# Counting routing digits twelve tiles at a time with 128 stationary columns

## The chip, the cores and the metric

The program runs on one core of one Trainium2 chip. The metric is the device time in microseconds (us) of one execution. The core has TensorE (PE in the profile, with its weight loads shown as PEld), VectorE (DVE), ScalarE (ACT), GpSimd (POOL) and SyncE (SP), which run side by side and are tied together by semaphores only.

## What is computed

The reference chains three stages over 4 x 768 = 3072 tokens of width 512: a linear attention with decay, a mixture of 8 experts (each expert takes at most 3072 / 8 = 384 tokens, the free pair of token and expert with the highest logit first), and one more two-layer network with ELU that all tokens go through.

```python
logits = x @ w_gate
order = np.argsort(-logits.flatten())
for idx in order:
    tok, e = int(idx) // E, int(idx) % E
    if assigned[tok] >= 0 or counts[e] >= cap:
        continue
    assigned[tok] = e
    counts[e] += 1
...
h = np.maximum(x[mask] @ w1[e], 0.0)
out[mask] = h @ w2[e]
...
h = x @ w_in
g = np.where(h > 0.0, h, np.exp(np.minimum(h, 0.0)) - 1.0)
return g @ w_out
```

## The kernel before

Attention and gate logits come first (up to about 147 us). Then the work goes in eight **slots**, one for each expert in the order in which experts fill up. A slot takes the 384 tokens of its expert through both networks, which need nothing from other tokens: 24 **steps** i = 0 to 23 (8 for the expert's hidden tiles, 16 for the second network's). Step i has an `up` part (12 matmuls with 384 moving columns, lines 559 to 561) that makes a tile of hidden values, and a `down` part (12 matmuls with 384 columns at lines 573 to 575 in the first eight steps, 9 with 512 columns at lines 583 to 585 later) that uses the tile two steps later. All of these multiply 128 x 128 stationary operands in three passes of a high and a low part.

While slot j is computed, the **routing** of slot j+1 is found on the side: the expert that fills first, and the value of its last token, by a radix search over a 32-bit key in 8 digits. One digit takes four moves between the engines:

- `mask` (DVE, line 907): for every token of the 24 tiles of 128 and each of 15 digit values, whether its key reaches it, in bf16.
- `count_wide` (PE, line 505): counts tokens by tile and expert. `stand` (128 tokens x 24 tiles x 8 experts, bf16) is the stationary operand, `mask` the moving one. Four tiles at a time: 32 stationary columns (4 tiles x 8 experts) by 60 moving ones (4 tiles x 15 values), 6 matmuls that add up in one place of bank 6. Only the blocks in which a tile meets itself count.
- `pred_wide` (DVE, lines 932 to 936): `own` keeps these blocks (a product with the constant `tile_of`), a reduction sums over tiles, and `tally_e` sets the 32 rows' tallies apart by expert.
- `spread_wide` (PE, line 511): a matmul with a matrix of ones, 32 rows by 128 columns, sums the tally over rows and hands it to all 128 partitions (120 moving columns).
- `pick_wide` (DVE, lines 943 to 945, then 907): takes the digit and makes the next mask.

Such a stop of PE between two parts of the main work is called a visit here. Digits 0 to 5 have a count visit before `up` of steps 2 to 7 and a spread visit after it; digit 6 lies around the last `down` parts of the first network; the count of digit 7 comes after `up` of step 9 and its spread after step 10. After step 11 comes `totals` (line 516), which needs the result of digit 7. The order is written out by hand for each engine. DVE works between these moves on the main path: the low part of the hidden tile (lines 1066, or 1057 and 1062), the low part of expert weights (`split_a`, line 1043). ACT makes the high parts (lines 654, 730, 736 to 740), POOL the low part of the `down` weights (line 1241). Slots 0 to 6 carry the digits of the next slot (7 x 8 = 56 wide digits). Slot 7 carries none; the routing of slot 0 is done ahead of the slots by another, narrow form (lines 492 and 497).

Visits of PE in the same loop that use all 128 rows and 128 columns: `totals` (line 516), `bases` (lines 520 and 521), the index groups (line 529) and the transposes of the gathered rows (line 540).

Of the kernel before, what the change touches and what calls it, by code (L numbers as in the profile page):

```python
# [18 lines left out]
BF16 = mybir.dt.bfloat16  # L19
F16 = mybir.dt.float16  # L20
I32 = mybir.dt.int32
U32 = mybir.dt.uint32
ALU = mybir.AluOpType
# [3 lines left out]
P = 128  # L27
DIGITS = 8
NT = 15
# [5 lines left out]
def shape_tables(B, H, S, D, E):  # L35

    tiles = B * S // P
    gamma = 1.0 - 2.0 ** (-5.0 - np.arange(H, dtype=np.float64))
    s = np.arange(P)
    scale = 1.0 / np.sqrt(D)  # L40
    lag = s[None, :] - s[:, None]
    by_half = np.r_[0:H:2, 1:H:2]
    decay = np.where(lag[:, None, :] >= 0, gamma[None, :, None] ** np.maximum(lag, 0)[:, None, :], 0.0) * scale
    head = 2 * np.arange(H // 2)[None, :] + (s[:, None] >= D)
    q_decay = gamma[head][:, :, None] ** (s[None, None, :] + 1.0) * scale
    k_decay = gamma[None, :] ** (P - 1.0 - s[:, None])
    s_decay = gamma[head] ** P
    ones = np.ones((P, 1))
    parts = {
        "ident": np.eye(P),  # L50
        "digit": ones * np.arange(1, NT + 1)[None, :],
        "prio": ones * (E - np.arange(E))[None, :],
        "eidx": ones * np.arange(E)[None, :],
        "token": (np.arange(tiles)[None, :] * P + s[:, None] - tiles * P // 2),
        "iota": ones * (s[None, :] + 1),
        "lower": (s[:, None] < s[None, :]) * 1.0,

        "tile_of": (s[:, None] // E == np.arange(4)[None, :]) * 1.0,
        "expert_of": (s[:, None] % E == np.arange(E)[None, :]) * 1.0,

        "decay": decay[:, by_half].reshape(P, -1),
        "q_decay": q_decay.reshape(P, -1),
        "k_decay": k_decay.reshape(P, -1),
        "s_decay": s_decay.reshape(P, -1),
    }
    cols, at = {}, 0
    for name, a in parts.items():
        cols[name] = (at, at + a.shape[1])
        at += a.shape[1]
    return np.concatenate(list(parts.values()), axis=1).astype(np.float32), cols  # L70


class Chain:
# [5 lines left out]
    def link(self, ins):  # L79
        ins.then_inc(self.sem, 1)  # L80
        self.n += 1
        self.eng.wait_ge(self.sem, self.base + self.n)
# [12 lines left out]
def build(nc, dims, qk, kv, w_gate, w1, w2, w_in, w_out, consts, out, cols):  # L95
    B, H, S, D = dims
    DM, E = w_gate.shape
# [3 lines left out]
    TILES = N // P  # L101
# [7 lines left out]
    STEPS = N1 + N2  # L109
    TPG = TILES // GROUPS  # L110
    HALF = TILES // 2
    QUAD = 4
    assert CPB - 2 == N2 // B and D == 64 and H * D == DM == 512 and N1 == 8 and N2 == 16 and TB == 3 and TILES % 2 == 0

    x_rows = nc.dram_tensor("x_rows", [N, DM], F32, kind="Internal").ap()
# [1 line left out]
    with ExitStack() as ctx:  # L117
        def sb(name, shape, dt=F32):
            return ctx.enter_context(nc.sbuf_tensor("sb_" + name, shape, dt))
# [4 lines left out]
        bank = [ctx.enter_context(nc.psum_tensor(f"bank{i}", [P, 512], F32)) for i in range(8)]  # L124
# [6 lines left out]
        def const(name):  # L131
            a, b = cols[name]
            return cst[:, a:b]
# [47 lines left out]
        best = sb("best", [P, TILES])  # L181
        pick3 = sb("pick3", [P, TILES, E])
        pick1 = sb("pick1", [P, TILES])
        stand = sb("stand", [P, TILES, E], BF16)
        free = sb("free", [P, TILES])
        key_s = sb("key_s", [P, TILES], I32)
        key = sb("key", [P, TILES], I32)
# [3 lines left out]
        rest = sb("rest", [P, TILES])  # L191
        mask = sb("mask", [P, TILES, NT], BF16)
        full = sb("full", [E, NT], BF16)
        own = sb("own", [QUAD * E, QUAD, NT])
        tally_e = sb("tally_e", [QUAD * E, E, NT], F16)
        ones_h = sb("ones_h", [QUAD * E, P], F16)
        most = sb("most", [P, NT])
        n_ok = sb("n_ok", [P, NT])
        n_digit = sb("n_digit", [P, 1])
# [6 lines left out]
        closing = sb("closing", [P, E])  # L206
# [66 lines left out]

            eng.sem_inc(passed, 1)  # L274

        COUNTS = slice(128, 128 + QUAD * NT)
        SUMS = slice(320, 320 + E * NT)
        TALLY = slice(448, 448 + NT)

# [106 lines left out]
        def _(pe):  # L386
            mm = nc.tensor.matmul
# [112 lines left out]

            def count_wide(n):
                pe.wait_ge(mask_ok, n + 1)
                for z in range(0, TILES, QUAD):
                    tiles = slice(z, z + QUAD)
                    last = mm(bank[6][0:QUAD * E, COUNTS], stand[:, tiles, :].rearrange("p c e -> p (c e)"),
                              mask[:, tiles, :].rearrange("p c t -> p (c t)"), start=(z == 0), stop=(z == TILES - QUAD))
                last.then_inc(cnt_done, 1)

            def spread_wide(n):
# [80 lines left out]
            def slot(j, more):  # L590

                g, n = j * STEPS, (j + 1) * DIGITS
                for i in range(2, N1):
                    if more:
                        count_wide(n + i - 2)
                    up(g + i, i, j)
                    if more:
                        spread_wide(n + i - 2)
                    down(g + i - 2, i - 2, i % 2, j)
                if more:  # L600
                    count_wide(n + 6)
# [183 lines left out]
        def _(dve):  # L785
            vec = nc.vector
            chain = Chain(dve, dve_ok)
            link = chain.link

            def bc_e(a):  # L790

                return a.unsqueeze(2).broadcast_to([P, a.shape[1], E])

            def row_e(a, ts=slice(0, TILES)):

                return a.unsqueeze(1).broadcast_to([P, ts.stop - ts.start, E])
# [71 lines left out]

            vec.memset(ones_b[:, :], 1.0)
            vec.memset(ones_h[:, :], 1.0)  # L870
            vec.memset(free[:, :], 1.0)
            vec.tensor_copy(iota_first, const("iota").unsqueeze(2).broadcast_to([P, P, TPG]))
            link(vec.tensor_copy(lower_b[:, :], const("lower")))
# [55 lines left out]
            def pred_wide(n):  # L929

                dve.wait_ge(cnt_done, n + 1)
                link(vec.tensor_tensor(own[:, :, :], bank[6][0:QUAD * E, COUNTS].rearrange("p (c t) -> p c t", c=QUAD),
                                       const("tile_of")[0:QUAD * E, :].unsqueeze(2).broadcast_to([QUAD * E, QUAD, NT]), ALU.mult))
                tally = bank[6][0:QUAD * E, TALLY]
                link(vec.tensor_reduce(tally, own[:, :, :].rearrange("p c t -> p t c"), AX, ALU.add))
                vec.tensor_tensor(tally_e[:, :, :], tally.unsqueeze(1).broadcast_to([QUAD * E, E, NT]),
                                  const("expert_of")[0:QUAD * E, :].unsqueeze(2).broadcast_to([QUAD * E, E, NT]),
                                  ALU.mult).then_inc(full_ok, 1)

            def pick_wide(n, again=True):  # L940
# [11 lines left out]

            def finish_a1(s):

                link(vec.scalar_tensor_tensor(out=pick3[:, :, :], in0=bc_e(rest[:, :]), scalar=0.0, in1=stand[:, :, :],
                                              op0=ALU.is_ge, op1=ALU.mult))
                link(vec.tensor_reduce(cnt_e[:, :], pick3[:, :, :].rearrange("p t e -> p e t"), AX, ALU.add))
                vec.tensor_copy(cnt_eb[:, :], cnt_e[:, :]).then_inc(cnte_ok, 1)
# [10 lines left out]
                vec.tensor_copy(e_int[:, :], e_val[:, :]).then_inc(e_ok, 1)  # L969

            def finish_a3(s):
                link(vec.tensor_tensor(pick3[:, :, :], stand[:, :, :], row_e(closing[:, :]), ALU.mult))
                link(vec.tensor_reduce(member[:, :], pick3[:, :, :], AX, ALU.add))
                vec.scalar_tensor_tensor(out=above[:, :], in0=rest[:, :], scalar=0.0, in1=member[:, :], op0=ALU.is_gt, op1=ALU.mult)
                link(vec.scalar_tensor_tensor(out=tied[:, :], in0=rest[:, :], scalar=0.0, in1=member[:, :], op0=ALU.is_equal, op1=ALU.mult))
                vec.tensor_tensor_scan(run_above[:, :], above[:, :], zeros[:, :], 0.0, ALU.add, ALU.add)
                link(vec.tensor_tensor_scan(run_tied[:, :], tied[:, :], zeros[:, :], 0.0, ALU.add, ALU.add))
                vec.tensor_copy(row_tot[:, 0:1], run_above[:, TILES - 1:TILES])
                vec.tensor_copy(row_tot[:, 1:2], run_tied[:, TILES - 1:TILES]).then_inc(row_ok, 1)
# [91 lines left out]
            def slot(j, more):  # L1071
                g, elu, n = j * STEPS, j * N2, (j + 1) * DIGITS
                for i in range(2, N1):
                    d = i - 2

                    def before(d=d):
                        pred_wide(n + d)

                    def beside(d=d):
                        pick_wide(n + d, again=(d != DIGITS // 2 - 1))  # L1080
                        if d == DIGITS // 2 - 1:
                            to_low_half()
                            masks()
                    step(g + i, i, None, j, **({"before": before, "beside": beside} if more else {}))
                if more:
                    pred_wide(n + 6)
# [53 lines left out]
            for half_key in range(2):  # L1140
# [7 lines left out]
                if half_key == 0:  # L1148
                    to_low_half()
                    masks_by_halves()  # L1150
            finish_a1(0)
            finish_a2(0)
            finish_a3(0)
            finish_b(0)
            finish_b2(0)
# [144 lines left out]
```

## Time and profile before

| | us |
|---|---|
| median of 3 runs | 1048.31 |
| lowest and highest | 1048.07, 1048.54 |
| the profiled execution | 1048.63 |
| its span from first to last instruction | 1046.8 |
| PE busy in the span | 1005.2 (96%) |
| DVE busy | 630.9 (60%) |
| ACT busy | 505.5 (48%) |
| POOL busy | 389.7 (37%) |

The profiled execution took 1.8 us more than its span, and 0.3 us more than the median. A row of the timeline has the start in us from the start of the span, the duration in us, the engine, the line of the kernel, the operation, the tiles out<-in, the shapes and how many such instructions are merged in the row; in brackets the idle time of the engine before it, and what ended that. Matmul ends are modelled and overlap the next matmul, so what a matmul costs is read from the starts of its neighbours. A shape 128*32 128x60 is a stationary operand of 128 rows and 32 columns with 60 moving columns.

### The profile page before, as it was taken

To read this page: it belongs to the slowest core of one execution; us is meant where nothing else is said; L and a number is where in the kernel's file an instruction comes from. 1 tells how busy PE (TensorE), PEld (TensorE's weight loads), DVE (VectorE), ACT (ScalarE), POOL (GpSimd) and SP (SyncE) were. 2 spreads that over 40 slices of the span, in tenths; PEclk is the share of its full clock that TensorE was granted. 3 is DMA by queue.
4 is the path that set the end of the run, shared out by engine and by line. 5 is a ranking of instruction groups with operands and counts; after the bars stand their busy time and mean duration, and the time that the engine had idled before them with its cause. 6 is when DMAs were issued, how large, how long until landed. Compare 5 with 4: busy or idle time off the path is not lost. (4 is left out here: it accounts for less than half of the span.)

```text
span 1046.8 us, 19670 instructions
## 1 busy us (share of the span) xinstructions
PE 1005.2 (96%) x6876; PEld 884.1 (84%) x6876; DVE 630.9 (60%) x1624; ACT 505.5 (48%) x1025; POOL 389.7 (37%) x316
## 2 busy tenths in 40 slices
PE   8999639999999999999999999999999999999996
PEld 6888537888888888889888988888888888899995
DVE  5777666577556755676557655765567556852321
ACT  3555303365526563556345644555365526563653
POOL 5777303134422433243423342344234422434233
PEclk9999859999999999999999999999999999999998
DMA  8999723041002300050004100410031001300000
GB/s 315 327 327 334 271 80 111 2 157 35 31 0 78 112 0 30 2 188 0 30 0 160 30 30 0 160 30 30 0 137 53 20 10 54 137 0 31 1 1 31
DMA packets 32757, 87.53 MB, mean 84 GB/s; under 512 B 3280, under 2 KB 3408, under 8 KB 32720
## 3 DMA queue, kind: packets, MB, share of 16 engines
q1 hardware_dynamic: 25424, 68.16, 18.5%
q0 software_dynamic: 3840, 12.59, 3.7%
q10 hardware_dynamic: 3456, 6.29, 1.6%
q8 instruction: 24, 0.39, 0.1%
q14 instruction: 13, 0.11, 0.0%
HBM read 74.44 MB, written 12.58 MB: 83 GB/s over the span
## 5 line engine op out<-in xcount | busy, mean ns | idle before, releaser
L559 PE MATMUL bank<-sb_yTh,sb_w_in_h 128*128 128x384 f32 x512 | 177.1, 346 | 0.0
L1241 POOL TENSOR_TENSOR sb_wb0l<-sb_w_out_raw,sb_wb0h 128x512 fp32r<-128x512 f32 x64 | 89.8, 1403 | 222.6 <-ACT sb_wb0h L654 222.6
L561 PE MATMUL bank<-sb_yTh,sb_w_in_l 128*128 128x384 f32 x512 | 172.2, 336 | 0.0
L560 PE MATMUL bank<-sb_yTl,sb_w_in_h 128*128 128x384 f32 x512 | 171.9, 336 | 0.0
L1241 POOL TENSOR_TENSOR sb_wb1l<-sb_w_out_raw,sb_wb1h 128x512 fp32r<-128x512 f32 x64 | 87.7, 1371 | 144.1 <-ACT sb_wb1h L654 144.0
L1057 DVE SCALAR_TENSOR_TENSOR bank<-bank,sb_h_pos 128x384 f32<-128x384 f32 x128 | 72.2, 564 | 96.1 <-ACT bank L740 93.5
L736 ACT ACTIVATE sb_h_neg<-bank 128x384 f32<-128x384 f32 x128 | 62.7, 490 | 79.4 <-PE bank L561 78.2
L559 PEld LDWEIGHTS bank<-sb_yTh,sb_w_in_h 128*128 128x128 f32 x512 | 96.3, 188 | 3.3
L560 PEld LDWEIGHTS bank<-sb_yTl,sb_w_in_h 128*128 128x128 f32 x512 | 96.3, 188 | 2.4
L561 PEld LDWEIGHTS bank<-sb_yTh,sb_w_in_l 128*128 128x128 f32 x512 | 96.1, 188 | 0.0
L1241 POOL TENSOR_TENSOR sb_wb1l<-sb_w_raw,sb_wb1h 128x512 fp32r<-128x512 f32 x32 | 41.1, 1284 | 105.5 <-ACT sb_wb1h L654 105.5
L1241 POOL TENSOR_TENSOR sb_wb0l<-sb_w_raw,sb_wb0h 128x512 fp32r<-128x512 f32 x32 | 41.2, 1287 | 85.3 <-ACT sb_wb0h L654 85.2
L740 ACT ACTIVATE bank<-sb_h_neg 128x384 f32<-128x384 f32 x128 | 63.5, 496 | 4.1
L737 ACT ACTIVATE sb_h_pos<-bank 128x384 f32<-128x384 f32 x128 | 62.6, 489 | 0.0
L943 DVE TENSOR_REDUCE sb_most<-bank 128x15 f32<-128x120 f32 x56 | 15.7, 280 | 65.7 <-PE bank L511 65.7
L559 PE MATMUL bank<-sb_xTh,sb_wa0h 128*128 128x384 f32 x128 | 45.2, 353 | 0.4 <-DVE sb_xTl L1122 0.4
L559 PE MATMUL bank<-sb_xTh,sb_wa1h 128*128 128x384 f32 x128 | 45.2, 353 | 0.0
L561 PE MATMUL bank<-sb_xTh,sb_wa0l 128*128 128x384 f32 x128 | 43.0, 336 | 0.0
L561 PE MATMUL bank<-sb_xTh,sb_wa1l 128*128 128x384 f32 x128 | 43.0, 336 | 0.0
L560 PE MATMUL bank<-sb_xTl,sb_wa0h 128*128 128x384 f32 x128 | 42.9, 335 | 0.0
L560 PE MATMUL bank<-sb_xTl,sb_wa1h 128*128 128x384 f32 x128 | 42.9, 335 | 0.0
L654 ACT ACTIVATE sb_hid2h<-bank 128x384 fp32r<-128x384 f32 x48 | 23.6, 491 | 39.3 <-DVE bank L1057 38.7
(256 smaller groups left out, 2642.1 us busy)
## 6 DMA issues: line engine op xcount, KB each, us to landing
sb_w_raw<-in_moe_w SPq DMA_DIRECT2D x14, 2048.0 KB, 10.9
sb_qk_in<-in_qk SPq DMA_DIRECT2D x24, 512.0 KB, 6.7
sb_kv_in<-in_kv SPq DMA_DIRECT2D x24, 512.0 KB, 5.8
x_rows<-sb_x_out ACTq DMA_DIRECT2D x24, 256.0 KB, 6.4
sb_w_in_raw<-in_w_in SPq DMA_DIRECT2D x16, 256.0 KB, 6.2
sb_w_out_raw<-in_w_out SPq DMA_DIRECT2D x16, 256.0 KB, 7.0
sb_w_raw<-in_moe_w SPq DMA_DIRECT2D x4, 1024.0 KB, 6.2
sb_tables<-in_consts SPq DMA_DIRECT2D x1, 774.0 KB, 5.2
```

Of the source, the lines that this page charges most:

```text
L559: mm(o, high[:, j, :], a[0][:, j, :], start=(j == 0), stop=False)
L560: mm(o, high[:, j, :], a[1][:, j, :], start=False, stop=False)
L561: last = mm(o, low[:, j, :], a[0][:, j, :], start=False, stop=(j == KT - 1))
L654: return nc.scalar.activation(o, i, ACT.Copy)
L736: nc.scalar.activation(h_neg[i % 2][:, :], h, ACT.Relu, scale=-1.0).then_inc(neg_ok, 1)
L737: nc.scalar.activation(h_pos[i % 2][:, :], h, ACT.Relu).then_inc(neg_ok, 1)
L740: nc.scalar.activation(h, h_neg[i % 2][:, :], ACT.Exp, scale=-1.0).then_inc(exp_ok, 1)
L943: link(vec.tensor_reduce(most[:, :], bank[6][:, SUMS].rearrange("p (e t) -> p t e", e=E), AX, ALU.max))
L1057: vec.scalar_tensor_tensor(out=h, in0=h, scalar=1.0, in1=h_pos[i % 2][:, :], op0=ALU.subtract, op1=ALU.add).then_inc(elu_ok, 1)
L1241: gp.tensor_tensor(wb[i % 2][1][:, :], raw, wb[i % 2][0][:, :].bitcast(F32), ALU.subtract).then_inc(wb_lo, 1)
```

## The change

The count takes twelve tiles at a time. The stationary operand is 16 tiles x 8 experts = 128 columns wide, the moving one 12 x 15 = 180 columns; there are two such matmuls per digit where there were six. The second begins at tile 12 and takes tiles 12 to 27, so `stand` gets four more tiles of zeros, written once by a new memset ahead of the slots. The product lands in all 128 partitions of bank 6. The four extra blocks of 8 rows meet no tile in `tile_of` (now 12 columns wide), so they add nothing. `own` becomes 128 x 180 (was 32 x 60), its reduction goes from 60 to 180 values per partition, `tally_e` and `ones_h` get 128 rows (were 32), and so does the spread matmul's stationary operand, now 128 x 128. No instruction of any engine changes its place, and the waits are the same ones.

```diff
-        "tile_of": (s[:, None] // E == np.arange(4)[None, :]) * 1.0,
+        "tile_of": (s[:, None] // E == np.arange(12)[None, :]) * 1.0,
...
-    QUAD = 4
+    SET = TILES // 2
+    ROWS = P // E
...
-        stand = sb("stand", [P, TILES, E], BF16)
+        stand = sb("stand", [P, HALF + ROWS, E], BF16)
...
-        own = sb("own", [QUAD * E, QUAD, NT])
-        tally_e = sb("tally_e", [QUAD * E, E, NT], F16)
-        ones_h = sb("ones_h", [QUAD * E, P], F16)
+        own = sb("own", [P, SET, NT])
+        tally_e = sb("tally_e", [P, E, NT], F16)
+        ones_h = sb("ones_h", [P, P], F16)
...
-        COUNTS = slice(128, 128 + QUAD * NT)
+        COUNTS = slice(128, 128 + SET * NT)
...
             def count_wide(n):
                 pe.wait_ge(mask_ok, n + 1)
-                for z in range(0, TILES, QUAD):
-                    tiles = slice(z, z + QUAD)
-                    last = mm(bank[6][0:QUAD * E, COUNTS], stand[:, tiles, :].rearrange("p c e -> p (c e)"),
-                              mask[:, tiles, :].rearrange("p c t -> p (c t)"), start=(z == 0), stop=(z == TILES - QUAD))
+                for z in range(0, TILES, SET):
+                    last = mm(bank[6][:, COUNTS], stand[:, z:z + ROWS, :].rearrange("p c e -> p (c e)"),
+                              mask[:, z:z + SET, :].rearrange("p c t -> p (c t)"), start=(z == 0), stop=(z == TILES - SET))
                 last.then_inc(cnt_done, 1)
...
             vec.memset(ones_h[:, :], 1.0)
+            vec.memset(stand[:, TILES:, :], 0.0)
...
                 dve.wait_ge(cnt_done, n + 1)
-                link(vec.tensor_tensor(own[:, :, :], bank[6][0:QUAD * E, COUNTS].rearrange("p (c t) -> p c t", c=QUAD),
-                                       const("tile_of")[0:QUAD * E, :].unsqueeze(2).broadcast_to([QUAD * E, QUAD, NT]), ALU.mult))
-                tally = bank[6][0:QUAD * E, TALLY]
+                link(vec.tensor_tensor(own[:, :, :], bank[6][:, COUNTS].rearrange("p (c t) -> p c t", c=SET),
+                                       const("tile_of").unsqueeze(2).broadcast_to([P, SET, NT]), ALU.mult))
+                tally = bank[6][:, TALLY]
                 link(vec.tensor_reduce(tally, own[:, :, :].rearrange("p c t -> p t c"), AX, ALU.add))
-                vec.tensor_tensor(tally_e[:, :, :], tally.unsqueeze(1).broadcast_to([QUAD * E, E, NT]),
-                                  const("expert_of")[0:QUAD * E, :].unsqueeze(2).broadcast_to([QUAD * E, E, NT]),
+                vec.tensor_tensor(tally_e[:, :, :], tally.unsqueeze(1).broadcast_to([P, E, NT]),
+                                  const("expert_of").unsqueeze(2).broadcast_to([P, E, NT]),
                                   ALU.mult).then_inc(full_ok, 1)
```

Two lines that read `stand` elsewhere (`finish_a1`, `finish_a3`) now name its first 24 tiles.

## Rows read from the trace of the kernel before

**Rows 1.** The page: busy time, share of the span, instructions of each engine.

```profile
PE 1005.2 (96%) x6876; PEld 884.1 (84%) x6876; DVE 630.9 (60%) x1624; ACT 505.5 (48%) x1025; POOL 389.7 (37%) x316
```

**Rows 2.** Waits, 166 to 930 us: who waited for whom, total us, times, longest.

```profile
PE bank L516 <- DVE sb_cnt_eb L958: 1.7, 7, 0.3
...
PEld bank L511 <- DVE sb_tally_e L936: 0.3, 1, 0.3
```

**Rows 3.** Timeline of PE, a spread and a count visit (columns explained above).

```profile
280.56 0.34 PE L560 MATMUL bank<-sb_xTl,sb_wa0h 128*128 128x384 f32 x1
...
282.30 0.34 PE L561 MATMUL bank<-sb_xTh,sb_wa0l 128*128 128x384 f32 x1
282.57 0.22 PE L511 MATMUL bank<-sb_tally_e,sb_ones_h 32*128 32x120 f16 x1
282.72 0.44 PE L573 MATMUL bank<-sb_hid0h,sb_wb0h 128*128 128x384 f32 x1
283.00 0.33 PE L574 MATMUL bank<-sb_hid0l,sb_wb0h 128*128 128x384 f32 x1
...
284.76 0.34 PE L575 MATMUL bank<-sb_hid0h,sb_wb0l 128*128 128x384 f32 x1
285.03 0.34 PE L505 MATMUL bank<-sb_mask,sb_stand 128*32 128x60 bf16 x6
285.30 0.44 PE L559 MATMUL bank<-sb_xTh,sb_wa1h 128*128 128x384 f32 x1
285.58 0.34 PE L560 MATMUL bank<-sb_xTl,sb_wa1h 128*128 128x384 f32 x1
```

**Rows 4.** Timeline of PE, the visit `bases` between two main parts.

```profile
337.31 0.40 PE L585 MATMUL bank<-sb_wb1h,sb_hid2l 128*128 128x512 f32 x1
337.55 0.18 PE L520 MATMUL bank<-sb_row_tot,sb_lower_b 128*128 128x2 bf16 x1
...
337.62 0.42 PE L559 MATMUL bank<-sb_yTh,sb_w_in_h 128*128 128x384 f32 x1
337.88 0.34 PE L560 MATMUL bank<-sb_yTl,sb_w_in_h 128*128 128x384 f32 x1
```

**Rows 5.** Timeline of PE, a visit of three transposes.

```profile
261.83 0.49 PE L540 MATMUL bank<-sb_consts,sb_xg 128*128 128x128 f32 x3
262.07 0.42 PE L559 MATMUL bank<-sb_yTh,sb_w_in_h 128*128 128x384 f32 x1
```

**Rows 6.** Timeline of DVE, digit 1 of a slot, then digit 7.

```profile
288.38 0.24 DVE L945 TENSOR_SCALAR sb_rest<-sb_rest,sb_n_digit 128x24 f32<-128x24 f32 x1
288.65 0.53 DVE L907 TENSOR_TENSOR sb_mask<-sb_rest,sb_consts 128x360 bf16<-128x360 f32 x1
...
289.57 0.68 DVE L1043 TENSOR_TENSOR sb_wa1l<-sb_w_raw,sb_wa1h 128x512 fp32r<-128x512 f32 x1
290.43 0.21 DVE L932 TENSOR_TENSOR sb_own<-bank,sb_consts 32x60 f32<-32x60 f32 x1 [0.18 <-PE bank L505]
...
290.95 0.27 DVE L936 TENSOR_TENSOR sb_tally_e<-bank,sb_consts 32x120 f16<-32x120 f32 x1
...
326.74 0.90 DVE L945 TENSOR_SCALAR sb_rest<-sb_rest,sb_n_digit 128x24 f32<-128x24 f32 x1
```

**Rows 7.** Groups by line and shape, 290 to 930 us: count, busy us, mean ns, idle.

```profile
L957 DVE TENSOR_REDUCE sb_cnt_e<-sb_pick 128x8 f32<-128x192 f32 x6 | 3.4, 572 | 0.2
```

**Rows 8.** Timeline of PE, around digit 7: `down` of step 8, and `totals`.

```profile
321.60 0.34 PE L561 MATMUL bank<-sb_yTh,sb_w_in_l 128*128 128x384 f32 x1
321.98 0.49 PE L583 MATMUL bank<-sb_wb0h,sb_hid2h 128*128 128x512 f32 x1
...
329.07 0.18 PE L516 MATMUL bank<-sb_cnt_eb,sb_ones_b 128*128 128x8 bf16 x1 [0.25 <-DVE sb_cnt_eb L958]
```

**Rows 9.** Timeline of POOL, the same stretch.

```profile
320.45 1.29 POOL L1241 TENSOR_TENSOR sb_wb0l<-sb_w_out_raw,sb_wb0h 128x512 fp32r<-128x512 f32 x1 [8.22 <-ACT sb_wb0h L654]
...
326.31 1.29 POOL L1241 TENSOR_TENSOR sb_wb0l<-sb_w_out_raw,sb_wb0h 128x512 fp32r<-128x512 f32 x1 [1.65 <-ACT sb_wb0h L654]
```

More of the change, by code:

```diff
@@ L953, in finish_a1 @@
             def finish_a1(s):
-                link(vec.scalar_tensor_tensor(out=pick3[:, :, :], in0=bc_e(rest[:, :]), scalar=0.0, in1=stand[:, :, :],
+                link(vec.scalar_tensor_tensor(out=pick3[:, :, :], in0=bc_e(rest[:, :]), scalar=0.0, in1=stand[:, 0:TILES, :],
                                               op0=ALU.is_ge, op1=ALU.mult))
@@ L971, in finish_a3 @@
             def finish_a3(s):
-                link(vec.tensor_tensor(pick3[:, :, :], stand[:, :, :], row_e(closing[:, :]), ALU.mult))
+                link(vec.tensor_tensor(pick3[:, :, :], stand[:, 0:TILES, :], row_e(closing[:, :]), ALU.mult))
                 link(vec.tensor_reduce(member[:, :], pick3[:, :, :], AX, ALU.add))
```

## The prediction

> **What bounds the kernel now.** I read the page first: PE is busy 96% of the span, DVE 60% [rows 1]. A busy PE need not be one that the work needs, so the waits come next. From 166 to 930 us, where all the wide digits lie, the matmul side of PE waited for another engine only at `totals`, 7 times, 1.7 us in all; its weight loads waited once for DVE at a spread, 0.3 us [rows 2]. So in the slots the end is set by the sum of what PE does, and time that PE loses between two matmuls counts in full. Such losses are not in the busy time; they are read from starts. In the timeline of PE [rows 3] the main matmuls with 384 columns start 0.174 us apart (ten steps from 280.56 to 282.30), which is 0.45 ns a column.
>
> **What a visit costs now** [rows 3]. Spread: from L561 at 282.30 to L574 at 283.00 there are 0.70 us; without the visit it would be two steps, 0.35. The visit costs 0.35 us. Its parts: 282.30 to 282.57 is 0.27, so 0.10 is lost on entry; the next main matmul starts 0.15 later, for 120 columns that stream in 120 x 0.45 ns = 0.05, so 0.10 is lost on leaving; and the one after it comes 0.28 later in place of 0.174, another 0.10. Count: from 284.76 to 285.58 are 0.82 us less 0.35, so 0.47 to 0.48 for six matmuls: 0.10 on entry (284.76 to 285.03), 0.15 for five steps of 0.03 between the six (the merged 0.34 less a single one's 0.19), 0.12 from the last to the next main matmul, of which 0.09 are more than its step, and 0.10 on the second main matmul. One digit costs 0.83 us, 56 digits 46 us.
>
> **What a full visit costs** [rows 4]. `bases` has two matmuls of 128 rows and 128 columns in a 16-bit type. It starts 0.24 us after a matmul of 512 columns (512 x 0.45 = 0.23): the entry costs 0.01. From its start to the next main matmul are 0.07 for both, so nothing is lost on leaving. Only the last loss is there too: 337.62 to 337.88 is 0.26, 0.09 over the step. So the two losses of 0.10 go with a side of 32, in 32 columns as in 32 rows, and the third goes with any visit.
>
> **The change on PE.** Count: 0.01 + two matmuls of 180 x 0.45 ns = 0.08 each + 0.09 = 0.26, so 0.22 less. Spread: 0.01 + 0.05 + 0.09 = 0.15, so 0.21 less (0.354 to 0.148 before rounding). Together 0.43 us a digit. What the trace lacks is a 16-bit matmul of 128 stationary columns with as many as 180 moving ones. The lower end of its cost is the 0.08 of the main matmuls' pace. The upper end is the transposes' [rows 5]: three in 0.24 us, the last step being about 0.03, so 0.105 for 128 columns; at that pace 180 columns take 0.15, the count 0.40, and it saves 0.07. I take 0.08, since the spread's 120 columns of a 16-bit type went at the main pace and transposes are another operation.
>
> **The price on DVE.** `own` goes from 60 to 180 values a partition. From L932 (60 in 0.21) and L907 (360 in 0.53) [rows 6] a value costs 1.07 ns, so 0.13 us more. The reduction gets 120 more as well: 0.13 at that rate; 0.36 at that of the slowest reduction there is, L957 with 192 values at a stride in 572 ns, 2.98 ns each [rows 7]. `pred_wide` grows by 0.26 to 0.49 us from its 0.79 (290.43 to 291.22); I take 0.3. More partitions cost nothing on an engine that works on all at once. Who waits for it? Let S be the start of a spread (287.59 in that digit, 5.02 after 282.57). DVE finishes mask and `split_a` at 290.25, S + 2.66, and then waits 0.18 for the count [rows 6]. After the change the count is done at about S + 0.05 + 0.26 (first two starts of `down`) + ten steps of 0.174 + 0.17 + 0.09 + 0.24 for the last matmul = S + 2.55, so DVE is now the later one by some 0.1 and begins `pred_wide` at S + 2.68; it ends at S + 3.77 (3.97 with the long reduction). The next spread is due at S + 5.02 - 0.43 = S + 4.59. Cover left: 0.6 to 0.8 us, so nothing of it shows. The mask is ready at 289.18, S + 1.59, and the next count is due at S + 2.2: 0.6 us of cover. ACT and POOL have more idle time than that in these steps.
>
> **Where the saving doesn't arrive: digit 7.** Its count lies between `up` of steps 9 and 10. `down` of step 8, right behind, starts at 321.98 where PE could have started it at 321.60 + 0.174 = 321.77: 0.21 late [rows 8]. It waits for POOL's part of the weights, 320.45 to 321.74 [rows 9], at the end of a chain over ACT, DVE, ACT and POOL that began with `up` of step 8. If PE comes 0.22 earlier, it waits 0.43. Its spread is followed by `totals`, which already waits for DVE [rows 2, 8], and DVE's work up to there hangs on the same chain and not on the spread. So digit 7 gives nothing, in all seven slots. `pred_wide` of digit 7 has 0.54 us of idle DVE behind it and stays covered.
>
> **Sum.** Digits 0 to 6 of 7 slots are 49. In slot 0 the spread of digit 0 waits for DVE already [rows 2], so this one saves nothing on arrival, gets 0.3 later with the longer `pred_wide` and only spares the 0.10 of leaving: +0.2. 48 digits x 0.43 = 20.6 saved, less 0.2, less 0.1 for the new memset, which stands ahead of work that PE waits for: 20.3 us. The profiled execution would go from 1048.6 to 1028.3; against the median of 1048.3, which is 0.3 lower, **1028.0 us**.
>
> **Rivals.**
> 1. Digit 7 counts too, if the chain isn't what held PE there: 56 x 0.43 = 24.1, 1024.2 us. For it: the late starts are small. Against: both of its visits lie before a start that was late already.
> 2. Wide matmuls are slower than the main pace. At the transposes' pace the digit saves 0.07 + 0.21 = 0.28, 48 of them 13.4, 1035.2 us. A second form of this is the weight load, which the spread had at 128 columns before and the count had not. In the index groups and in `bases` such loads go by at 0.03 to 0.04 a matmul [rows 4], so I give it little. The Trainium skill, TensorE: Matmul & The Clock Gate, section LDWEIGHTS, has a rule that speaks against the change here: a load takes its number of columns divided by 1.2 ns, which is 107 ns for 128 columns and 27 for 32. By that rule the two loads would set the count's pace, the count would save 0.17, and the time would be an estimated 1030.4 us. The two matmuls of `bases` in 0.07 us disagree with it.
> 3. DVE becomes the bound in the digit steps. If `pred_wide` or the mask comes late by a few tenths, PE waits, and a wait costs PE its preloaded weights as well: L583 in [rows 8] came 0.2 late and was itself 0.15 us longer to its successor. Half of the saving would go, 1038 us.
> 4. Slower than before, by POOL and DVE getting in each other's way. In digit 7, L945 took 0.90 us in place of 0.24 and ended at 327.64, when POOL's L1241 (326.31 to 327.60) ended [rows 6, 9]. In digits 0 to 6 POOL's operation is over some 0.9 us before L945 starts. If the shorter step brought them together, up to 1.3 us would be added ahead of the mask; 0.6 are covered, 0.7 would be a wait of PE with 0.15 for the weights behind it, 0.85 against the 0.43 saved: 48 x 0.42 = 20 us more, 1068 us. It decides once L945 is delayed by 0.9 us (0.6 + 0.43 - 0.15). Against it: POOL starts after the `down` part that ends the step, so it moves with PE.
> 5. The side of 32 isn't the cause and the entry and leaving losses stay (the change doesn't do what it says). The count is then 0.46, the digit saves 0.02: 1047.6 us. Against: seven visits of `bases` without them.
>
> **How the numbers follow.** Forecast 0.66 (1026.5 to 1030); rival 1 0.08; rival 2 0.11; rival 3 0.07; rival 4 0.03; rival 5 0.05. The range reaches from rival 1 to rival 2, both within bounds of the unknown cost: 1023.5 to 1035.5, which holds 0.85. About 0.2% of the time, 2 us, is what a measurement of this kernel can tell from no change. Faster by more: forecast and rivals 1 to 3, 0.92; within: rival 5, 0.05; slower: 0.03.
>
> **What would show it.** In the timeline of PE: spread starts 0.01 after its turn, the next main matmul 0.05 to 0.06 behind it; two count matmuls 0.08 apart; the second main matmul after either still 0.26 behind the first; a step from spread to spread of 4.59 us (5.02 before). Start to start of `totals` in two slots 107.2 us (110.2 before). `down` of step 8 and `totals` each wait some 0.2 us longer. DVE: L932 0.33, L935 0.38 to 0.61, no wait for the count in digits 1 to 5. The forecast falls if waits of PE for the mask or the tally appear in the slots, for which the first digit of a slot is the tightest place (DVE copies output rows ahead of it), or if the two count matmuls start more than 0.1 apart.

## The result, and the profile after

The changed kernel takes 1025.76 us (median of 4 runs, 1024.74 to 1026.08), the kernel before, run beside it, 1048.20. The ratio is 0.9781, 95% interval 0.9769 to 0.9792: 22.4 us less, where 20.3 were forecast. The span of the profiled execution went from 1046.8 to 1023.7 us, 23.1 less.

The page of the changed kernel, engines and the TensorE clock (its lines after 508 are one line further on for DVE and POOL, so `pred_wide` is lines 933 to 937, L943 is L944, L945 is L946, L907 is L908):

```profile
PE 977.5 (95%) x6652; PEld 873.5 (85%) x6652; DVE 650.5 (64%) x1625; ACT 505.5 (49%) x1025; POOL 389.4 (38%) x316
PEclk9999858999999999999999999999999999999999
```

The 224 matmuls that are gone are the four that each of 56 counts has lost. Now the timeline of PE of the changed kernel, a spread and the count after it, beside [rows 3]:

```profile
284.14 0.34 PE L561 MATMUL bank<-sb_xTh,sb_wa1l 128*128 128x384 f32 x1
284.32 0.23 PE L511 MATMUL bank<-sb_tally_e,sb_ones_h 128*128 128x120 f16 x1
284.36 0.42 PE L573 MATMUL bank<-sb_hid1h,sb_wb1h 128*128 128x384 f32 x1
284.62 0.34 PE L574 MATMUL bank<-sb_hid1l,sb_wb1h 128*128 128x384 f32 x1
...
286.36 0.34 PE L575 MATMUL bank<-sb_hid1h,sb_wb1l 128*128 128x384 f32 x1
286.54 0.33 PE L505 MATMUL bank<-sb_mask,sb_stand 128*128 128x180 bf16 x2
286.66 0.42 PE L559 MATMUL bank<-sb_xTh,sb_wa0h 128*128 128x384 f32 x1
286.92 0.34 PE L560 MATMUL bank<-sb_xTl,sb_wa0h 128*128 128x384 f32 x1
...
288.86 0.23 PE L511 MATMUL bank<-sb_tally_e,sb_ones_h 128*128 128x120 f16 x1
```

Read it by starts. The spread comes 0.18 us after L561, one step and nothing lost (0.27 before). The next main matmul is 0.04 behind it (0.15 before), the second 0.26 behind the first, the one loss that stays. The visit costs 284.62 - 284.14 - 0.35 = 0.13 us (0.35 before). The count costs 286.92 - 286.36 - 0.35 = 0.21 (0.48 before), and from spread to spread it is 288.86 - 284.32 = 4.54 us (5.02 before). From `totals` at 323.21 (below) to the one of the next slot at 429.95 there are 106.74 us (110.19 before): 3.45 less a slot, which is seven digits at 0.49. There are six such stretches between two `totals`; with the 2.5 us by which the first of these `totals` comes earlier (216.25 against 218.77) they are the 23.1 us of the span.

DVE of the changed kernel in the same digit, beside [rows 6]:

```profile
286.31 0.68 DVE L1044 TENSOR_TENSOR sb_wa1l<-sb_w_raw,sb_wa1h 128x512 fp32r<-128x512 f32 x1
286.91 0.35 DVE L933 TENSOR_TENSOR sb_own<-bank,sb_consts 128x180 f32<-128x180 f32 x1
287.29 0.49 DVE L936 TENSOR_REDUCE bank<-sb_own 128x15 f32<-128x180 f32 x1
287.81 0.28 DVE L937 TENSOR_TENSOR sb_tally_e<-bank,sb_consts 128x120 f16<-128x120 f32 x1
```

The product takes 0.35 us in place of 0.21, the reduction 0.49 in place of 0.25. The bracket with the wait for the count is gone: DVE has become the later of the two there, as worked out. That holds for digits 1 to 3. In digits 5 and 6 DVE has no expert weights to split, and it still waits 0.52 us for the count (0.78 before). The tally is ready at 288.09, and the spread starts at 288.86, so PE doesn't wait for it.

Digit 7 of the changed kernel, PE, beside [rows 8]:

```profile
315.54 0.34 PE L561 MATMUL bank<-sb_yTh,sb_w_in_l 128*128 128x384 f32 x1
316.17 0.49 PE L583 MATMUL bank<-sb_wb0h,sb_hid2h 128*128 128x512 f32 x1 [0.29 <-POOL sb_wb0l L1242]
...
323.21 0.18 PE L516 MATMUL bank<-sb_cnt_eb,sb_ones_b 128*128 128x8 bf16 x1 [0.43 <-DVE sb_cnt_eb L959]
```

`down` of step 8 is 0.46 late (316.17 - 315.54 - 0.174; 0.21 before), and the profile now names POOL. `totals` waits longer too, 0.43 in the bracket in place of 0.25. What the visits of digit 7 save turns into these two waits.

And the spread of digit 0 in slot 0, the only one that waits for its tally:

```profile
172.55 0.23 PE L511 MATMUL bank<-sb_tally_e,sb_ones_h 128*128 128x120 f16 x1 [0.59 <-DVE sb_tally_e L937]
172.85 0.42 PE L573 MATMUL bank<-sb_hid0h,sb_wb0h 128*128 128x384 f32 x1
```

In the kernel before this spread started at 172.16 and the next main matmul at 172.46. So it comes 0.39 us later now, and the main matmul is 0.30 behind it in both kernels: a spread that PE had to wait for gained nothing on leaving.

### The profile page after: what moved, and what is told of

It reads as the page before. It is cut to its first block and busy times, and to the rows that moved or that the text cites. A ratio compares the mean times of both kernels' runs of the same rounds, so it can differ in the third digit from the quotient of the medians.

```text
span 1023.7 us, 19223 instructions
## 1 busy us (share of the span) xinstructions
PE 977.5 (95%) x6652; PEld 873.5 (85%) x6652; DVE 650.5 (64%) x1625; ACT 505.5 (49%) x1025; POOL 389.4 (38%) x316
## 5 line engine op out<-in xcount | busy, mean ns | idle before, releaser
L561 PE MATMUL bank<-sb_yTh,sb_w_in_l 128*128 128x384 f32 x512 | 172.4, 337 | 0.0
L561 PEld LDWEIGHTS bank<-sb_yTh,sb_w_in_l 128*128 128x128 f32 x512 | 96.1, 188 | 0.0
L561 PE MATMUL bank<-sb_xTh,sb_wa1l 128*128 128x384 f32 x128 | 43.2, 338 | 0.0
L561 PE MATMUL bank<-sb_xTh,sb_wa0l 128*128 128x384 f32 x128 | 43.2, 337 | 0.0
L1225 POOL DMA_INDIRECT sb_xg<-x_rows,sb_idx_next x24 | 23.2, 967 | 49.0 <-DVE sb_idx_next L1020 44.1
```

The costliest lines, as they stand in the source:

```text
L561: last = mm(o, low[:, j, :], a[0][:, j, :], start=False, stop=(j == KT - 1))
L1225: gp.indirect_dma_start(out=xg[:, t, :], out_offset=None, in_=x_rows[:, :], in_offset=bass.IndirectOffsetOnAxis(ap=idx_next[:, t:t + 1], a ...
```

## Experiments

All ratios are to the kernel before in runs of the same chip.

### Each half alone

The theory: the two losses go with a side of 32. The rival: what pays is having fewer matmuls. The first run widens only the spread of the kernel before, with 96 rows of zeros:

```diff
-        tally_e = sb("tally_e", [QUAD * E, E, NT], F16)
-        ones_h = sb("ones_h", [QUAD * E, P], F16)
+        tally_e = sb("tally_e", [P, E, NT], F16)
+        ones_h = sb("ones_h", [P, P], F16)
...
+            vec.memset(tally_e[:, :, :], 0.0)
...
-                vec.tensor_tensor(tally_e[:, :, :], tally.unsqueeze(1).broadcast_to([QUAD * E, E, NT]),
+                vec.tensor_tensor(tally_e[0:QUAD * E, :, :], tally.unsqueeze(1).broadcast_to([QUAD * E, E, NT]),
```

> The kernel before with the spread alone widened to 128 rows (96 of them zeros); the counts keep their six matmuls with 32 columns, DVE does what it did. If a side of 32 costs 0.10 us on entry and 0.10 on leaving, a spread visit falls from 0.356 to 0.13 us and a count stays at 0.48: 48 x 0.225 = 10.8 us less, about 1037.4. If what counts is the number of matmuls in a visit, nothing changes: 1048.

Measured: 1036.66 us, ratio 0.9886 (0.9869 to 0.9902). PE in its timeline:

```profile
285.05 0.34 PE L561 MATMUL bank<-sb_xTh,sb_wa1l 128*128 128x384 f32 x1
285.23 0.23 PE L511 MATMUL bank<-sb_tally_e,sb_ones_h 128*128 128x120 f16 x1
285.27 0.42 PE L573 MATMUL bank<-sb_hid1h,sb_wb1h 128*128 128x384 f32 x1
285.53 0.34 PE L574 MATMUL bank<-sb_hid1l,sb_wb1h 128*128 128x384 f32 x1
```

One matmul as before, with the same 120 columns and four times the rows: 0.13 us in place of 0.35. The second run widens only the stationary side of the counts (`stand` gets twelve more tiles of zeros) and keeps all six matmuls, DVE and the spread:

```diff
-                    last = mm(bank[6][0:QUAD * E, COUNTS], stand[:, tiles, :].rearrange("p c e -> p (c e)"),
+                    last = mm(bank[6][:, COUNTS], stand[:, z:z + 16, :].rearrange("p c e -> p (c e)"),
```

> The kernel before with the stationary side of the counts alone widened to 128 columns: still six matmuls with 60 moving columns, of which only the first 32 rows of the product are used; spread and DVE as before. If the side of 32 costs the two losses, a count falls from 0.48 to about 0.28 us (0.01 on entry, five steps of 0.03, 0.03 to the next main matmul, 0.09 behind it): 48 x 0.20 = 9.6 us less, 1038.6. If the saving of the change came from having two matmuls in place of six, nothing changes: 1048.

Measured: 1037.99 us, ratio 0.9904 (0.9887 to 0.9922).

```profile
288.07 0.34 PE L575 MATMUL bank<-sb_hid1h,sb_wb1l 128*128 128x384 f32 x1
...
288.25 0.34 PE L505 MATMUL bank<-sb_mask,sb_stand 128*128 128x60 bf16 x6
288.43 0.42 PE L559 MATMUL bank<-sb_xTh,sb_wa0h 128*128 128x384 f32 x1
288.69 0.34 PE L560 MATMUL bank<-sb_xTl,sb_wa0h 128*128 128x384 f32 x1
```

Six matmuls cost 0.27 us where they cost 0.48 with 32 columns. So the rival falls: the number of matmuls explains only what is left, 0.27 to 0.21. The two halves give 12.2 and 10.8 us; with the 0.06 us of the four dropped matmuls in 48 counts (2.9) they would make 25.9, and the whole change gives 22.4. The 95% intervals of the three ratios reach 1.2 to 1.8 us either way, so the traces are the better sum: from `totals` to `totals` the two runs save 1.7 and 1.6 us a slot, with 7 x 0.06 for the dropped matmuls 3.7, against the change's 3.45. The visits alone would give 7 x (0.22 + 0.21 + 0.06) = 3.4; the 0.3 by which the two runs are over it weren't traced further; the pace of the main matmuls, which isn't the same in every kernel (see the run with 96 below), may hold them.

### How wide must a side be?

Eight tiles at a time, so 64 columns in the count and 64 rows in the spread:

```diff
-        "tile_of": (s[:, None] // E == np.arange(4)[None, :]) * 1.0,
+        "tile_of": (s[:, None] // E == np.arange(8)[None, :]) * 1.0,
...
-    QUAD = 4
+    QUAD = 8
```

> Counts eight tiles at a time: 64 stationary columns, 120 moving ones, three matmuls; spread with 64 rows. Theory A (only a side of 32 costs): about the time of the change, 1026 to 1027. Theory B (the Trainium skill, TensorEngine Tiling (Array Packing), section Available Configurations: the array is split for sides of 32 and of 64, and a change between such modes drains it): the two losses stay in every visit, count 0.42 to 0.45, spread 0.355, so 1045 to 1047. Theory C (any side under 128): the same as B.

Measured: 1049.09 us, ratio 1.0005 (0.9996 to 1.0015), so no change against the kernel before that could be measured. PE, a count:

```profile
289.26 0.34 PE L575 MATMUL bank<-sb_hid1h,sb_wb1l 128*128 128x384 f32 x1
289.53 0.35 PE L505 MATMUL bank<-sb_mask,sb_stand 128*64 128x120 bf16 x3
289.81 0.44 PE L559 MATMUL bank<-sb_xTh,sb_wa0h 128*128 128x384 f32 x1
290.09 0.34 PE L560 MATMUL bank<-sb_xTl,sb_wa0h 128*128 128x384 f32 x1
```

Both losses are there: 0.27 before the visit, 0.28 behind the first main matmul, 0.48 in all, the same as six matmuls with 32 columns. A spread with 64 rows, whose L561 ahead of it starts at 286.80, comes in 0.27 after it, and the main matmul 0.15 behind it, as with 32 rows:

```profile
287.07 0.22 PE L511 MATMUL bank<-sb_tally_e,sb_ones_h 64*128 64x120 f16 x1
287.22 0.45 PE L573 MATMUL bank<-sb_hid1h,sb_wb1h 128*128 128x384 f32 x1
```

Then 12 tiles, with 96 columns and 96 rows and no tiles of zeros (the same edit with 12):

> Counts twelve tiles at a time with 96 stationary columns (no tiles of zeros), 180 moving ones, two matmuls; spread with 96 rows. Theories A and B (96 is not a size into which the array is split): no losses, a time within 1 us of the change, 1025 to 1027. Theory C (any side under 128 costs): count 0.41, spread 0.355, 1045.

Measured: 1023.84 us, ratio 0.9764 (0.9748 to 0.9780).

```profile
285.83 0.34 PE L575 MATMUL bank<-sb_hid1h,sb_wb1l 128*128 128x384 f32 x1
286.00 0.32 PE L505 MATMUL bank<-sb_mask,sb_stand 128*96 128x180 bf16 x2
286.11 0.42 PE L559 MATMUL bank<-sb_xTh,sb_wa0h 128*128 128x384 f32 x1
286.37 0.34 PE L560 MATMUL bank<-sb_xTl,sb_wa0h 128*128 128x384 f32 x1
```

The count costs 0.20 us and nothing is lost on the way in. Of the three theories B holds: sides of 32 and of 64 cost, 96 and 128 don't. That agrees with the Trainium skill, TensorEngine Tiling (Array Packing), section Available Configurations, where the array is split for sides of 64 and 32 only, and its section Key Properties, by which a change of the mode drains the engine. What the runs show is the price, about 0.10 us on the way in and 0.10 on the way out; that a drain takes this time, no row shows. The padding to 128 was not needed: at 96 the counts are 0.015 us shorter, the step from spread to spread is 4.49 us in place of 4.54. Some 0.03 of that step lie in main matmuls of equal shape, whose starts are now and then 0.18 apart in place of 0.17 in the changed kernel; why is open.

### Is digit 7 free, and the others not?

The changed kernel, with the count of one digit issued three times over:

```diff
-                for z in range(0, TILES, SET):
+                for z in times * [0, SET]:
```

> The changed kernel, with the count of digit 3 of each slot issued three times over (six matmuls in place of two, same result). Two more pairs at 0.09 us a matmul are 0.36 us. In digit 3 PE waits for nobody, so all of it should show, in 7 slots 2.5 us: 1028.3.

> The same as the run with digit 3, but at digit 7. If PE waits behind this count anyway, for a chain over ACT, DVE and POOL (0.45 us ahead of the down part of step 8 in the trace of the change), the 0.36 us disappear in that wait: 1025.8, no change. If that wait isn't what I take it for, 2.5 us more, as with digit 3.

Measured: at digit 3 1027.71 us, ratio 0.9807 (0.9790 to 0.9823), at digit 7 1025.02, ratio 0.9777 (0.9761 to 0.9794). The intervals against the kernel before overlap, but the runs themselves don't (1027.12 us and up, against 1025.54 and down). The traces say why. The repeated count of digit 3 costs 0.53 us in place of 0.21 (291.39 - 290.52 - 0.35, against 286.92 - 286.36 - 0.35), and from `totals` to `totals` there are 107.07 us, 0.33 more than in the changed kernel:

```profile
290.52 0.34 PE L575 MATMUL bank<-sb_hid2h,sb_wb0l 128*128 128x384 f32 x1
290.70 0.65 PE L505 MATMUL bank<-sb_mask,sb_stand 128*128 128x180 bf16 x6
291.13 0.42 PE L559 MATMUL bank<-sb_xTh,sb_wa1h 128*128 128x384 f32 x1
291.39 0.34 PE L560 MATMUL bank<-sb_xTl,sb_wa1h 128*128 128x384 f32 x1
```

With the same load at digit 7 the slot stays at 106.74, and the wait ahead of `down` of step 8 has shrunk from 0.46 to 0.15 (315.64 - 315.32 - 0.174):

```profile
312.87 0.65 PE L505 MATMUL bank<-sb_mask,sb_stand 128*128 128x180 bf16 x6
...
315.32 0.34 PE L561 MATMUL bank<-sb_yTh,sb_w_in_l 128*128 128x384 f32 x1
315.64 0.49 PE L583 MATMUL bank<-sb_wb0h,sb_hid2h 128*128 128x512 f32 x1
```

### Why is a visit cheaper than its columns?

The changed kernel's visits are shorter than I had worked out: count 0.21 against 0.26, spread 0.13 against 0.15. `totals` with 8 columns costs 0.12 beyond its wait (0.04 to the next start, 0.26 less a step behind it), nearly what the spread costs with 120. So the columns of the last matmul of a visit seem to be free. The test puts one more matmul at the end of each spread visit, with 8 and with 176 columns:

```diff
                 mm(bank[6][:, SUMS], ones_h[:, :], tally_e[:, :, :].rearrange("p e t -> p (e t)"),
-                   start=True, stop=True).then_inc(bc_done, 1)
+                   start=True, stop=True)
+                mm(bank[6][:, 128:128 + 8], ones_b[:, :], stand[:, :, :].rearrange("p c e -> p (c e)")[:, 0:8],
+                   start=True, stop=True).then_inc(bc_done, 1)
```

> The changed kernel with one more 16-bit matmul (128 stationary columns, 8 moving ones, result unused) at the end of every spread visit. It costs 0.03 to 0.04 us in 48 visits that count, 1.4 to 1.9 us: 1027.5.

> The same with 176 moving columns in the added matmul. If the moving columns cost their stream time, 168 x 0.45 ns = 0.076 us more than with 8 columns in 48 visits, 3.6 us over that run: 1031. If the last matmul of a visit is hidden under the load of the next main weights (in the trace of the change a visit with one matmul of 120 columns costs 0.131 us and totals with 8 columns 0.125 beyond its wait), the columns of the added one are free, but those of the spread ahead of it now show, so the time equals that with 8 columns within 0.5 us.

Measured: 1027.28 us, ratio 0.9798 (0.9781 to 0.9814), with 8 columns; 1028.20, ratio 0.9805 (0.9788 to 0.9821), with 176. 0.9 us lie between the medians, well under the 3.6 of the stream time, and from `totals` to `totals` there are 107.10 us with 8 columns and 107.07 with 176. First the run with 8 columns, then that with 176:

```profile
285.55 0.23 PE L511 MATMUL bank<-sb_tally_e,sb_ones_h 128*128 128x120 f16 x1
285.61 0.17 PE L513 MATMUL bank<-sb_stand,sb_ones_b 128*128 128x8 bf16 x1
285.64 0.42 PE L575 MATMUL bank<-sb_hid1h,sb_wb1h 128*128 128x384 f32 x1
285.90 0.34 PE L576 MATMUL bank<-sb_hid1l,sb_wb1h 128*128 128x384 f32 x1
```

```profile
285.38 0.23 PE L511 MATMUL bank<-sb_tally_e,sb_ones_h 128*128 128x120 f16 x1
285.44 0.24 PE L513 MATMUL bank<-sb_stand,sb_ones_b 128*128 128x176 bf16 x1
285.47 0.42 PE L575 MATMUL bank<-sb_hid1h,sb_wb1h 128*128 128x384 f32 x1
285.73 0.34 PE L576 MATMUL bank<-sb_hid1l,sb_wb1h 128*128 128x384 f32 x1
```

The start of the main matmul is 0.03 us behind the added one in both. The spread, with another matmul behind it, now takes 0.06 to the next start (0.04 before). A matmul inside a visit pays for its columns, the last one doesn't: its stream falls into the 0.26 us in which PE gets the weights of the second main matmul. That this load is what it hides under is my reading; the runs show only that the width makes no difference.

### What does the longer tally cost where it isn't covered?

The changed kernel with product and reduction of the tally done twice:

```diff
+                link(vec.tensor_reduce(tally, own[:, :, :].rearrange("p c t -> p t c"), AX, ALU.add))
+                link(vec.tensor_tensor(own[:, :, :], bank[6][:, COUNTS].rearrange("p (c t) -> p c t", c=SET),
+                                       const("tile_of").unsqueeze(2).broadcast_to([P, SET, NT]), ALU.mult))
                 link(vec.tensor_reduce(tally, own[:, :, :].rearrange("p c t -> p t c"), AX, ALU.add))
```

> The changed kernel with the product and the reduction of the tally done twice on DVE, 0.9 us more a digit. In the trace of the change the tally is ready 0.6 us before the weight load of the spread (digit 1: 288.09 against 288.68). If that is the cover, the spread comes 0.3 us late and pays 0.2 to 0.25 us for the weights of the next main matmul, as in digit 0 of slot 0 (0.30 in place of 0.04): 0.5 us in 48 digits, 24 us more, 1050. That would bound the price of rival 3. If DVE had no cover, 0.9 us or more a digit, over 43 us. If it had ample cover, no change.

Measured: 1071.98 us, ratio 1.0222 (1.0205 to 1.0239), 46 us over the change where I expected 24. In the middle of a slot a spread visit costs 0.38 us (0.13 with the single tally), so 0.25 more and not the 0.5 I gave it. What I had not foreseen is the head of each slot. DVE of this run, its columns with the idle time in brackets, then PE:

```profile
284.33 0.34 DVE L933 TENSOR_TENSOR sb_own<-bank,sb_consts 128x180 f32<-128x180 f32 x1 [2.37 <-issue]
```

```profile
286.42 0.23 PE L511 MATMUL bank<-sb_tally_e,sb_ones_h 128*128 128x120 f16 x1 [2.90 <-DVE sb_tally_e L940]
```

DVE stood for 2.3 to 2.5 us with nothing to wait for that the profile shows, in six slots, and PE waited 2.8 to 3.0 us for the tally. In this run DVE's loop has 16 operations more, and the slot begins right after its jump back. The profile lists 43 packets on the DMA queue for instructions (q14), against 13 in each of the other runs: 30 more, for six standstills. That fits code that had to be fetched anew; no run tested it.

A second cost came behind the first. After five of the six waits of PE the granted clock fell to 0.50 of full speed, the 1.2 GHz level, for some 3 to 7 us (from 288 to 291 us it is 0.50 throughout; in the changed kernel it is 1.00 in all these slots). After the wait that ended at 514.00 it stayed at 1.00, and from `totals` to `totals` that slot takes 112.37 us, the five others 113.76 to 114.80. So 5.6 us of each of six slots, 34 in all, came without the clock, and 9 more us with it; slot 0 has 3 more. The run shows that the cover is short of 0.9 us, and it doesn't give the clean price of going beyond it.

### A version that beats both

The trace of the change shows 0.46 us lost ahead of `down` of step 8 in the slots, behind POOL's weights, and another 0.10 behind its first matmul (0.33 to the next start, where 0.23 is the step; the expectation below has 0.16, too much). They are late because ACT makes its half after ELU of step 8, though the weights need no result. ACT idles 2.3 us at the turn to the second network. The edit on the changed kernel:

```diff
                     copy(hid[i % 3][0][:, :], h).then_inc(h_hi, 1)
-                    split_b(g, i, slot)
+                    if i > N1:
+                        split_b(g, i, slot)
...
+                split_b(g + N1, N1, j)
                 for d in range(KT):
                     if d < KT - 1:
                         act.wait_ge(y_done, j * (KT - 1) + (d + 1))
```

> The changed kernel, with ACT's split of the down weights of step 8 moved ahead of its four copies at the turn to the second network, where ACT idles 2.3 us. POOL's part is then ready long before, so the down part of step 8 starts on time (0.45 us late and 0.16 us behind it in the trace of the change), and the chain of ACT over steps 8 to 10 is up to 0.5 us shorter. Up to totals the bound is then DVE, which has the longer tally of digit 7 on its way (0.15 us of idle left before L1058): 0.15 us a slot in slots 0 to 6, the whole 0.6 in slot 7, about 1.5 us less than the change: 1024.2. If the bound up to totals is ACT's chain alone, 0.5 x 7 + 0.6 = 4 us less: 1021.7.

Measured: 1023.00 us, ratio 0.9761 (0.9745 to 0.9778), between the two theories. No wait stands ahead of `down` of step 8 any more, but `totals` is held by DVE, whose tally runs into the time of its ELU operation (L939 and L1060 follow without a pause):

```profile
314.45 0.28 DVE L939 TENSOR_TENSOR sb_tally_e<-bank,sb_consts 128x120 f16<-128x120 f32 x1
314.65 0.56 DVE L1060 SCALAR_TENSOR_TENSOR bank<-bank,sb_h_pos 128x384 f32<-128x384 f32 x1
...
317.57 0.57 DVE L1060 SCALAR_TENSOR_TENSOR bank<-bank,sb_h_pos 128x384 f32<-128x384 f32 x1 [1.25 <-ACT bank L740]
```

Next, with that tally behind the ELU operation of step 9:

```diff
-                          N1 + 1: lambda: pred_wide(n + 7),
...
                     vec.scalar_tensor_tensor(out=h, in0=h, scalar=1.0, in1=h_pos[i % 2][:, :], op0=ALU.subtract,
                                              op1=ALU.add).then_inc(elu_ok, 1)
+                    between()
...
+                         between=(lambda: pred_wide(n + 7)) if more and i == N1 + 1 else nothing)
```

> The same, with the tally of digit 7 on DVE moved behind the ELU operation of step 9, where DVE idles 0.56 and later 1.25 us. Both theories: 0.5 us a slot and 0.6 in the last, 4 us less than the change: 1021.7. If it equals the run with the early split alone, DVE's tally was not in the way.

Measured: 1021.86 us, ratio 0.9748 (0.9732 to 0.9764), 3.9 us under the change. `totals` to `totals` is 106.2 us, 0.5 less than in the change. And both edits with sides of 96:

> Both of these moves on the kernel with sides of 96 (1023.8): 4 us less, 1019.8, if the three edits add up.

Measured: 1019.21 us, ratio 0.9727 (0.9711 to 0.9743), the fastest kernel here and 6.5 us under the changed one, though its interval is taken against the kernel before.

## Why the prediction was right, and where its size was off

- **What bounds the kernel**: PE's own order. This held: 0.49 us less a digit on PE came out as 3.45 us a slot.
- **Two losses of 0.10 us belong to the side of 32**: held, and shown by three runs apart from the change (spread alone, count alone, 64 against 96). The forecast of 0.01 on entry and 0.26 behind the first main matmul reads the same in the rows after. What it missed is that a side of 64 costs the same; the trace of before had no visit between main matmuls with such a side.
- **The cost of a full visit**: this term was mis-sized. I gave the last matmul of a visit its stream time, 0.08 and 0.05 us. It takes 0.03 and 0.04 to the next start, whatever its width. So a digit saved 0.49 us, not 0.43, and 48 of them 23.5, not 20.6. The trace of before had a hint: `bases`, whose matmuls have one and two columns, needed 0.03 to 0.04 to the next start each, as much as the 120 columns of the spread need now; I read that as the price of a matmul without columns and put the stream time beside it. Rival 2, slower wide matmuls, was out, and with it the rule of the Trainium skill on weight loads that the prediction set beside it: two loads of 128 columns and two streams of 180 went by in 0.12 us.
- **DVE is covered**: held. `pred_wide` grew from 0.79 to 1.18 us, 0.4 and within the 0.26 to 0.49, over the 0.3 I took. The reduction grew by 0.24, halfway between the two rates (0.13 and 0.36). One sign missed: DVE was to wait for no count in digits 1 to 5, and in digit 5 it still waits 0.52.
- **Digit 7 gives nothing**: held, shown by the two runs with repeated counts.
- **Slot 0**: the spread of digit 0 was put at 0.2 us worse; both visits of that digit together are 0.37 worse (count 0.27 less, spread 0.64 more). Two terms were off: the 0.3 for the longer tally should have been 0.4, and the 0.10 that I took off for leaving wasn't there to save, since the next main matmul starts 0.30 behind that spread in both kernels.
- **POOL and DVE don't collide** in digits 0 to 6: L946 takes 0.24 to 0.27 us there, rival 4 didn't come up. One price in rivals 3 and 4 was misread: the late L583 of [rows 8] is 0.10 us longer to its successor, not 0.15, as it is followed at a step of 0.23 for 512 columns and not 0.174.

Against 20.3 us forecast stand 22.4 in the medians and 23.1 in the spans. The visits explain 2.9 more, the longer tally in slot 0 takes 0.2 back.

## What to carry to other kernels

Where small matmuls are set between large ones, look at the distance of starts around them, since the loss on the way in and out is in nobody's busy time. Try both sides of such a matmul at 96 or more, by padding or by taking more tiles at once, even if it does four times the work: 96 were as good as 128 here and 64 as bad as 32. Then see who becomes late: this saving arrives only where no other engine's chain ends soon after.

## What the runs showed of the hardware

- Passing between full matmuls and ones with a side of 32 or 64, rows or columns, cost 0.10 us each way: 0.27 ahead of the visit in place of 0.18, and 0.15 behind the spread in place of 0.04. With sides of 96 and 128 at most 0.01 was lost on the way in.
- The last small matmul ahead of a main one cost 0.03 us to the next start, with 8 as with 176 moving columns.
- A weight load of 96 columns in bf16 has a record of 122 ns, one of 128 columns 98 ns. From the instructions of line 505 by duration (lowest, median, highest, in ns), first of the changed kernel, then of the one with sides of 96:

```profile
L505 PEld LDWEIGHTS bank<-sb_mask,sb_stand x112: 95/98/103, 169.5 to 847.1; 128*128 128x128 bf16 x112
```

```profile
L505 PEld LDWEIGHTS bank<-sb_mask,sb_stand x112: 120/122/124, 169.2 to 845.1; 128*96 128x96 bf16 x112
```

  That fits the Trainium skill, TensorE: Matmul & The Clock Gate, section Weight-path perf modes, by which a fast load needs 128 columns and a type other than FP32. In these visits it didn't show: the count was no slower with 96.
- A longer loop of DVE (16 operations more) brought 2.4 us of standstill at the head of six slots, and 30 more packets on the instruction queue; the changed kernel shows neither. After five of the six waits of nearly 3 us that PE had behind it, the granted clock was 0.50 for 3 to 7 us.
